# One order of work moved on four engines of a fused attention, rational MLP and routed-experts kernel

## The edit

On ACT, behind a row, the exponentials of the next pair come first, then `x_high`, then `g_high` (before: `g_high`, `x_high`, exponentials); in a row's own step `pair_out` moves ahead of `numerator`. On DVE the order of refinement, quotient and maxima behind a row stays; `pair_inverse` and `normalize_pair` move to the step ahead of the pair's row. POOL takes each `weight_low` at the head of its step, and the fifteen routing constants in five parts in steps 17 to 21 instead of all in step 16. Weight block `FB + 1` is split by POOL ahead of the loop and no longer by DVE. Two rows, several pieces of the tail and most pieces of the routing move by one step, and the normalisation of attention step 17 moves behind the first numerator.

```diff
--- before.py
+++ after.py
@@ -65,23 +65,24 @@
 WARM = (4, 1)
 
 LONE = FIRST + 2
-ROWS = [1, 3, 6, 8, 11, 13, *range(FB - 1, 2 * FB - 1, 2), *range(2 * FB - 1, 3 * FB, 3)]
+ROWS = [1, 3, 6, 8, 11, 13, *range(FB - 1, 2 * FB - 1, 2), 31, 34, 37, 39, 42, 45]
 TURN_OF = {at: FIRST + n for n, at in enumerate(ROWS)}
 SCORE_OF = {at: FIRST + n + 1 for n, at in enumerate(ROWS[:-1])}
 UNITS = FIRST + (NS - FIRST) // 2
 
 TAIL_AT = FB + LAG
 TAIL_END = 13
-TAIL_OF = {18: (0, 0), 20: (0, 1), 22: (0, 2), 24: (0, 4), 26: (0, 6), 30: (0, 9), 32: (0, 11),
-           35: (1, 0), 36: (1, 1), 38: (1, 2), 39: (1, 3), 41: (1, 4), 44: (1, 6), 47: (1, 9), 48: (1, 11)}
+TAIL_OF = {18: (0, 0), 20: (0, 1), 22: (0, 2), 24: (0, 4), 26: (0, 6), 30: (0, 9), 33: (0, 11),
+           35: (1, 0), 36: (1, 1), 38: (1, 2), 40: (1, 3), 41: (1, 4), 43: (1, 6), 46: (1, 9), 49: (1, 11)}
 TAIL_OF.update({2 * FB + TAIL_AT + n: (2, n) for n in range(TAIL_END)})
 LATE_OF = {22: (0, 3)}
-NEXT_OF = {25: (0, [4]), 27: (0, [5, 7]), 29: (0, [8]), 30: (0, [9]), 31: (0, [10]),
-           41: (1, [4]), 42: (1, [5]), 44: (1, [7]), 45: (1, [8]), 46: (1, [12]), 47: (1, [9, 10])}
+NEXT_OF = {24: (0, [4]), 26: (0, [5, 7]), 28: (0, [8]), 30: (0, [9]), 32: (0, [10]),
+           41: (1, [4]), 43: (1, [5]), 44: (1, [7, 8]), 46: (1, [12]), 47: (1, [9, 10])}
 NEXT_OF.update({2 * FB + TAIL_AT + n: (2, [n]) for n in range(TAIL_END)})
 OUT_AT = {TAIL_AT + g * FB: g for g in range(ALL - 1)}
 STAR_AT = 3 * FB - 1
-STAR_ROWS_AT = 3 * FB + 1
+STAR_ROWS_AT = 3 * FB + 2
+CONSTS_AT = [FB + 1 + k for k in range(5)]
 
 SW = 2 * KD
 STAR_W = 2 * SW
@@ -126,6 +127,11 @@
 
 def after_row(i):
     return i - 1 in TURN_OF
+
+
+def quick(i):
+
+    return i > 2 and after_row(i)
 
 def program(nc, ah, wh, ab, w_gate, w1, w2, out):
     fp32, f32r, bf16, i32 = mybir.dt.float32, mybir.dt.float32r, mybir.dt.bfloat16, mybir.dt.int32
@@ -658,26 +664,31 @@
         link(nc.gpsimd.affine_select(ident[:], ident[:], [[-1, P]], ALU.not_equal, 1.0, base=0, channel_multiplier=1))
         pool.sem_inc(ident_made, 1)
 
-        def route_consts():
+        def route_consts(part):
             loose = dict(allow_small_or_imprecise_dtypes=True)
-            link(nc.gpsimd.iota(W8[:], [[0, GTILES], [-1, E]], base=E, channel_multiplier=0, **loose))
...
-            pool.sem_inc(r_consts, 1)
+            if part == 0:
+                link(nc.gpsimd.iota(W8[:], [[0, GTILES], [-1, E]], base=E, channel_multiplier=0, **loose))
+                link(nc.gpsimd.iota(E_col[:], [[0, GTILES], [CE, E]], base=0, channel_multiplier=0, **loose))
+                link(nc.gpsimd.iota(iota_b[:], [[1, P]], base=0, channel_multiplier=0, **loose))
+            elif part == 1:
+                link(nc.gpsimd.iota(iota_c[:], [[1, COLS]], base=0, channel_multiplier=0, **loose))
+                link(nc.gpsimd.iota(tile_id[:], [[P, TT]], base=-N, channel_multiplier=0, **loose))
+                link(nc.gpsimd.iota(part_id[:], [[0, 1]], base=0, channel_multiplier=1, **loose))
+            elif part == 2:
+                link(nc.gpsimd.iota(table_f[:, 4, :], [[1, ER]], base=-1, channel_multiplier=0, **loose))
+                link(nc.gpsimd.iota(rank_id[:], [[1, ER], [0, ER]], base=0, channel_multiplier=0, **loose))
+                link(nc.gpsimd.memset(earlier[:], 1.0))
+            elif part == 3:
+
+                link(nc.gpsimd.affine_select(earlier[:], earlier[:], [[1, ER], [-1, ER]], ALU.is_gt, 0.0, base=0, channel_multiplier=0))
+                link(nc.gpsimd.memset(ones[:], 1.0))
+
+                link(nc.gpsimd.affine_select(before[:], ones[:], [[1, P]], ALU.is_gt, 0.0, base=0, channel_multiplier=-1))
+            else:
+                link(nc.gpsimd.memset(carry[:], 0.0))
+                link(nc.gpsimd.memset(ids_sum[:], 0.0))
+                link(nc.gpsimd.memset(gate_s[:], 0.0))
+                pool.sem_inc(r_consts, 1)
 
         def weight_high(c):
             pool.wait_ge(stage_in[slot_of(c)], landed(c))
@@ -686,10 +697,14 @@
         def weight_low(c):
             dst = slice(c * CHUNK, (c + 1) * CHUNK)
 
-            if c < FB:
+            if c < SPLIT_FIRST:
                 pool.wait_ge(split_pool, c + 1)
+            elif c == FB + 1:
+                pool.wait_ge(split_pool, SPLIT_FIRST + 1)
+            elif c < FB:
+                pool.wait_ge(split_pool, c + 2)
             elif c % 2:
-                pool.wait_ge(split_dve, (c - FB) // 2 + 1)
+                pool.wait_ge(split_dve, (c - FB) // 2)
             else:
                 pool.wait_ge(split_act, (c - FB) // 2 + 1)
             nc.gpsimd.tensor_tensor(w_lo[:, dst], staged(c), w_hi[:, dst], ALU.subtract).then_inc(split_lo, 1)
@@ -741,23 +756,24 @@
         for s in range(SPLIT_FIRST):
             weight_high(s)
             weight_low(s)
+        weight_low(FB)
+        weight_high(FB + 1)
+        weight_low(FB + 1)
         pool.wait_ge(coef_ready, 3)
 
         for i in range(NI):
-            if i >= 2 and after_row(i):
+            if 3 <= i <= FB:
+                weight_low(FB + i - 1)
+            if quick(i):
                 g_low(i - 1)
             denominator(i)
-            if i == 1:
-                weight_low(FB)
-            if i >= 1 and not (i >= 2 and after_row(i)):
+            if i >= 1 and not quick(i):
                 g_low(i - 1)
-            if 2 <= i <= FB:
-                weight_low(FB + i - 1)
             if i in SPLIT_LATE:
                 weight_high(SPLIT_LATE[i])
                 weight_low(SPLIT_LATE[i])
-            if i == FB:
-                route_consts()
+            if i in CONSTS_AT:
+                route_consts(CONSTS_AT.index(i))
             if i == STAR_ROWS_AT:
                 pool.wait_ge(star_ready, 1)
                 first = pool.value_load(star_i[0:1, 0:1], min_val=0, max_val=E - 1)
@@ -1353,17 +1369,15 @@
                 reciprocal(i - 1)
             if i in OUT_AT:
                 x2_out(OUT_AT[i])
-            if after_row(i):
-                g_high(i - 1)
-                x_high(TURN_OF[i - 1])
             if i - 1 in SCORE_OF:
                 for s in steps_of(SCORE_OF[i - 1]):
                     exponent(s)
+            if after_row(i):
+                x_high(TURN_OF[i - 1])
+            if quick(i):
+                g_high(i - 1)
             if i != 1:
                 magnitude(i)
-            if i == 0:
-                exponent(FIRST + 1)
-                sum_eps(FIRST + 1)
             if i in TAIL_OF:
                 G, n = TAIL_OF[i]
                 if 1 <= n <= GTILES:
@@ -1373,10 +1387,13 @@
             if i == 1:
                 out_of_psum(FIRST)
                 out_of_psum(FIRST + 1)
+            elif i in TURN_OF:
+                pair_out(TURN_OF[i])
             numerator(i)
-            if i in TURN_OF and i > 1:
-                pair_out(TURN_OF[i])
-            if i >= 1 and not after_row(i):
+            if i == 0:
+                exponent(FIRST + 1)
+                sum_eps(FIRST + 1)
+            if i >= 1 and not quick(i):
                 g_high(i - 1)
             if 0 < i < FB and i % 2 == 0:
                 weight_high(FB + i)
@@ -1779,8 +1796,6 @@
         normalize(FIRST)
 
         row_max(FIRST + 1)
-        row_inverse(FIRST + 1)
-        normalize(FIRST + 1)
         for i in range(NI):
             if i in OUT_AT:
                 x2_out(OUT_AT[i])
@@ -1795,15 +1810,16 @@
                     row_max(s)
             if after_row(i):
                 x_low(TURN_OF[i - 1])
+            if i > 1 and i + 1 in TURN_OF:
+                pair_inverse(TURN_OF[i + 1])
+                normalize_pair(TURN_OF[i + 1])
             if i in TAIL_OF:
                 tail_out(*TAIL_OF[i])
-            if i - 1 in SCORE_OF:
-                pair_inverse(SCORE_OF[i - 1])
-                normalize_pair(SCORE_OF[i - 1])
-            if i == 2:
-                weight_high(FB + 1)
             numerator(i)
-            if 1 < i < FB and i % 2:
+            if i == 0:
+                row_inverse(FIRST + 1)
+                normalize(FIRST + 1)
+            if 2 < i < FB and i % 2:
                 weight_high(FB + i)
             if i in STAR_X_AT:
                 star_x_low(STAR_X_AT[i])
```

## The program it belongs to

```python
# q, k, v: (2, 8, 768, 64), 4 sink keys, a window of 128 keys; x: (1536, 512)
scores = scale * np.matmul(q, k.transpose(0, 1, 3, 2))
scores = np.where(is_sink | in_window, scores, -1e9)
a = np.exp(scores - np.max(scores, axis=-1, keepdims=True))
x = np.matmul(a / (np.sum(a, axis=-1, keepdims=True) + 1e-9), v)   # turned to (1536, 512)

h = x @ w_in                                                       # (1536, 2048)
P = a[0] + a[1] * h + a[2] * h**2 + a[3] * h**3
Q = 1.0 + abs(b[0]) * abs(h) + abs(b[1]) * h**2
x = (P / (Q + 1e-6)) @ w_out                                       # (1536, 512)

e = argmax(x @ w_gate)                                             # 8 experts, capacity 384
y = max(x_of_e @ w1[e], 0) @ w2[e]                                 # the tokens of each expert, in order
out = gate * y[token]
```

## Where the time went without the edit

| what | value |
|---|---|
| time, median of 3 runs | 464.37 us (463.1 to 467.37) |
| the profiled execution | 460.35 us, span 458.6 us |
| PE busy | 417.9 us (91%) |
| DVE busy | 330.6 us (72%) |
| ACT busy | 276.9 us (60%) |
| POOL busy | 273.7 us (60%) |
| PE busy of 50 us, from 100 / 150 / 200 / 250 / 300 / 350 us | 44.70 / 46.58 / 42.33 / 48.90 / 45.89 / 49.34 us |
| PE waits for `w_lo` of POOL (L695) | 9.7 us in 8 waits |
| chain that ended last, by engine | PE 39%, DVE 24%, ACT 16%, POOL 13%, issue 7% |

### Its profile

One profiled execution on the slowest core, in us unless ns is written; L12 is line 12 of the kernel. 1 busy time (PEld: TensorE's weight loads), 2 busy tenths in 40 slices (PEclk: granted clock), 3 DMA queues, 4 the chain that ended last, 5 costly groups with the idle time before them and its releaser, 6 DMA issues.

```text
span 458.6 us, 8268 instructions
## 1 busy us (share of the span) xinstructions
PE 417.9 (91%) x2690; PEld 348.9 (76%) x2691; DVE 330.6 (72%) x918; ACT 276.9 (60%) x700; POOL 273.7 (60%) x297
## 2 busy tenths in 40 slices
PE   8998699799998699999788999999979999999994
PEld 5667587677877587878667787888768888879973
DVE  3876676777775778778777877787977598973355
ACT  6997566656665666764665766666457667673300
POOL 7994569668777355444544554554458966668301
PEclk9999889899999899999999999999999999999999
DMA  7993233941321312211021122000053300004001
GB/s 219 357 288 95 70 102 83 324 109 58 93 82 36 111 55 58 57 55 50 6 58 55 27 98 56 13 1 1 0 184 115 94 24 24 0 1 138 1 24 48
DMA packets 30075, 37.49 MB, mean 82 GB/s; under 512 B 3536, under 2 KB 21968, under 8 KB 30032
## 3 DMA queue, kind: packets, MB, share of 16 engines
q1 hardware_dynamic: 29552, 35.39, 25.3%
q0 software_dynamic: 480, 1.57, 1.0%
HBM read 29.87 MB, written 7.08 MB: 81 GB/s over the span
## 4 chain that ended last, share of the span: by engine, by line
PE 39%; DVE 24%; ACT 16%; POOL 13%; issue 7%; POOLq 0%; DVEq 0%; ACTq 0%
PE y L829 15%; PE sc_odd L829 13%; PE sc_even L829 7%; ACT prob L1208 7%; POOL h_den L704 6%; POOL h_den L707 5%; DVE h_den L1527 4%; DVE h_num L1536 4%; DVE sc_odd L1530 4%; ACT h_inv L1266 3%; ACT sc_odd L1269 2%; DVE h_num L1546 2%; ACT h_inv L1277 2%; DVE h_num L1544 2%; POOL w_lo L695 1%
## 5 line engine op out<-in xcount | busy, mean ns | idle before, releaser
L704 POOL TENSOR_SCALAR h_den<-h_inv,coef 128x384 f32<-128x384 f32 x64 | 57.1, 892 | 84.9 <-ACT h_inv L1277 84.6
L712 POOL TENSOR_TENSOR g_lo<-h_num,g_hi 128x384 fp32r<-128x384 f32 x64 | 65.0, 1016 | 60.7 <-ACT g_hi L1294 60.7
L829 PE MATMUL sc_odd<-x_hi,w_hi 128*128 128x384 f32 x256 | 89.0, 348 | 3.9 <-DVE h_num L1536 3.2
L829 PE MATMUL y<-w_hi,g_hi 128*128 128x512 f32 x192 | 81.0, 422 | 10.7 <-POOL w_lo L695 9.7
L829 PE MATMUL sc_odd<-x_hi,w_lo 128*128 128x384 f32 x256 | 86.4, 337 | 0.0
L829 PE MATMUL sc_odd<-x_lo,w_hi 128*128 128x384 f32 x256 | 85.9, 336 | 0.0
L1527 DVE SCALAR_TENSOR_TENSOR h_den<-h_den,coef,sc_odd 128x384 f32<-128x384 f32 x64 | 39.2, 612 | 53.2 <-ACT sc_odd L1269 53.0
L829 PE MATMUL y<-w_hi,g_lo 128*128 128x512 f32 x192 | 77.1, 402 | 0.0
L829 PE MATMUL y<-w_lo,g_hi 128*128 128x512 f32 x192 | 76.9, 400 | 0.0
L1266 ACT ACTIVATE h_inv<-h_den,coef 128x384 f32<-128x384 f32 x64 | 39.4, 615 | 52.9 <-POOL h_den L707 52.0
L707 POOL TENSOR_TENSOR h_den<-h_den,h_inv 128x384 f32<-128x384 f32 x64 | 68.1, 1064 | 5.3
(11 more groups left out here) (247 smaller groups left out, 777.0 us busy)
## 6 DMA issues: line engine op xcount, KB each, us to landing
qk<-ah SPq DMA_DIRECT2D x40, 178.0 KB, 2.9
stage<-wh SPq DMA_DIRECT2D x26, 256.0 KB, 3.3
vs<-ah SPq DMA_DIRECT2D x48, 128.0 KB, 2.8
sw<-w SPq DMA_DIRECT2D x16, 256.0 KB, 2.9
result<-zeros SPq DMA_DIRECT2D x1, 3072.0 KB, 13.3
x_dram<-x2s SPq DMA_DIRECT2D x12, 256.0 KB, 2.4
spare<-wh SPq DMA_DIRECT2D x6, 256.0 KB, 4.3
qk_spare<-ah SPq DMA_DIRECT2D x8, 178.0 KB, 4.3
```

The source lines that it names most:

```text
L704: nc.gpsimd.tensor_scalar(h_den[:, s], u, coef[:, AB + 1:AB + 2], coef[:, AB:AB + 1], ALU.mult, ALU.add).then_inc(lin_ready, 1)
L712: nc.gpsimd.tensor_tensor(g_lo[:, s], h_num[:, s], g_hi[:, s], ALU.subtract).then_inc(glo_ready, 1)
L829: return nc.tensor.matmul(dst, lhsT, rhs, start=start, stop=stop)
```

## Measured

Run time went up by 3.3%.

| kernel | median of its runs | before, in the same comparison | ratio (95% interval) |
|---|---|---|---|
| changed | 478.65 us (475.55 to 478.78, 4 runs) | 463.74 us (459.96 to 467.37, 4 runs) | 1.0334 (1.0252 to 1.0415) |

The kernel became slower by 15 us. The profiled execution of the changed kernel took 478.58 us, with a span of 476.9 us (before: 460.35 and 458.6). PE was busy for 421.3 us against 417.9 us, so about as much work stands in a longer span: its busy share fell from 91% to 88%.

What follows compares the result with a forecast made beforehand. PE was taken to bound the kernel only in part, elsewhere waiting for a loop through POOL, ACT and DVE. Terms of +8, -5, -4.5 and -1 us summed to -2.5 us: 462 us, range 454 to 471.

Steps and rivals of the forecast that it cites:

- The loss of about 1 us per row: Behind a row, `x_high` (0.34 us) and `g_high` (0.51 us) precede the magnitude and `g_low` precedes the denominator: about +1 us each.
- some 8 rows that are not hidden under PE: In the loop through the other engines, about +1 us for each of some 8 rows: +8 us.
- The prediction's other side: Behind 14 rows, 0.85 us plus `g_low`'s 1 us tells in full: 474 us; slower by over 1% had chance 0.25.
- Routing pieces off the loop: Group 0's pieces between numerator and refinement, 1.85 us and three more like it, move into DVE's idle time: about -5 us.
- The constants in five parts: Fifteen constants held POOL 4 us, then PE waited 3.8 us for maxima; spread over five steps: about -4.5 us.
- The lower clock: PE's granted clock sank to 0.72 after its 3.8 us wait for the maxima behind the constants.
- A freer start and earlier weights: Earlier `weight_low` and a freer start of the kernel give perhaps -1 us.
- these waits hid behind the loop: PE's waits for `w_lo` lie where the loop through the other engines, not PE, sets the pace; no separate size.

## Afterwards

### Why the prediction was wrong

**The main cause.** Behind a row (a step in which PE also works off a pair of attention steps) the changed kernel lets ACT take the four exponentials ahead of the high part of the quotient (`g_high`). This made the kernel slower: putting this one order back in the changed kernel gave 456.29 us in place of 478.65 us (0.9872 of the kernel before, in place of 1.0334). Making this change alone in the kernel before gave 480.33 us against 461.82 us, 18.5 us. With `g_high` alone moved, and the attention output's high part (`x_high`) left in place, it was still 478.11 us against 460.84 us. The maxima, for which the exponentials wait, come on DVE behind the quotient, for which `g_high` waits. So the exponentials could not begin sooner, ACT stood idle for 2.59 us in front of them, and the work that had filled this wait went behind them, onto the way to the next denominator. In the timeline the denominator began 1.24 us later against the last exponential: 0.64 us of that is `x_high` and `g_high` on ACT, and 0.60 us is POOL's low part (`g_low`, 1.02 us), which can only follow `g_high` and which POOL takes ahead of the denominator. With this order changed alone and the denominator put ahead of `g_low`, the 45 steps from 3 to 48 took 292.04 us in place of 300.04 us (280.68 us in the kernel before).

**The loss of about 1 us per row: right in kind and size.** Times of steps are read here and below from the start of ACT's magnitude in one step to that in the next, in the profiled executions. The prediction put the cost at +1 us behind a row, from 0.34 us of `x_high`, 0.51 us of `g_high` and a little for `g_low`. With the order alone changed it was 1.02 us per row on average, 19.4 us over 19 rows. The share of `g_low` was not a little: in the one row read above it was 0.60 us of 1.24 us.

**The step that failed: the overlap, "some 8 rows that are not hidden under PE: +8 us".** The prediction charged the 1 us to 8 of the 19 rows and took the others to be hidden under a busy PE. The term came to about 20 us: 18.5 us with the order alone, 21 us by the ratios when it was put back in the changed kernel. Of the 19 rows from step 3 on, 18 paid, also where PE looked full. In the kernel before PE was busy for 41.9 of the 42 us from 260 to 302 us, yet in steps 33 to 45, of which this stretch is the middle, four rows cost 1.1 us each with the order alone changed. A busy PE was taken as a sign that the loop through the other engines had time to spare. It had next to none: with the order alone changed, the time to the magnitude of step 35 went from 8.09 to 8.72 us, and that to the next one from 4.45 to 4.84 us, 1.0 us together, where the one delay that was read at a denominator is 1.2 us. From this follows, as an estimate, a slack of some 0.2 us: PE and the loop were nearly as long as each other, so an added delay came out almost whole. The prediction's other side, the delay in full behind 14 rows, also where PE is just bound, had the right mechanism. Its number does not follow from its terms: 14 rows of 1.85 us are 25.9 us, which with the forecast gains of 10.5 us gives about 480 us and not the stated 474 us. It had too few rows and too much for each; that its terms come near the measured 478.65 us is luck, since both the cost and the gains are some 5 us too high.

**Routing pieces off the loop, -5 us: right in direction, somewhat smaller.** The pieces were read as 1.85 us between numerator and refinement, four times. With the ACT order put back, the steps 26, 28, 30 and 32 took 8.20, 8.36, 8.25 and 8.27 us where they had taken 8.79, 9.46, 9.36 and 9.45 us, 4.0 us less. From step 18 to step 33 the net was 3.0 us. One piece cost less than its 1.85 us because the refinement also waits for ACT's reciprocal, which in the kernel before ended at 214.25 us, so that the piece up to 215.50 us held it up 1.25 us:

```profile
213.75 0.50 ACT L1269 ACTIVATE sc_odd<-h_inv 128x384 f32<-128x384 f32 x1
```

With the normalisation put back too, these four steps took 8.21, 8.36, 8.26 and 8.27 us, so they don't owe it to the normalisation; no run moved the routing pieces alone.

**The constants in five parts, -4.5 us: right in direction, 3.3 us.** With the ACT order put back, the step from 17 to 18 took 8.20 us in place of 11.51 us. No run moved the constants alone. The lower clock, which the prediction put down to the wait behind the constants, was not always won back. In the kernel before it was 0.72 from 152 to 158 us, in the changed kernel 1.00; but with the ACT order put back it was 0.50 from 147 to 150 us, after PE had been busy for 0.98 of the 3 us before, and the step was shorter all the same. PE's wait of 3.8 us for maxima shrank to two waits with 2.3 us in the changed kernel and 2.7 us with the ACT order put back.

**A freer start and earlier weights, -1 us: 3 us.** With the ACT order put back the loop reaches step 3 at 53.39 us in place of 56.44 us. From step 3 to 17 it takes 86.4 us in place of 86.7 us, though 9.7 us of PE's waits for `w_lo` had gone. That these waits hid behind the loop was right.

**What the sum left out.** The changed kernel normalises a pair in the step ahead of its row. Where rows are three steps apart this is a step in which DVE has no time over: ACT waited 3.41 us for DVE's numerator there, and 0.74 us with the normalisation in its old place. With the ACT order put back, the steps 33 to 48 took 91.3 us against 84.9 us before, and 86.8 us with the normalisation put back too. In the times it did not show: 456.29 us without it put back and 455.19 us with it, intervals that overlap; in the profiled executions the steps 3 to 33 took 1.7 us more with it put back. The move gave back about 1 us two steps behind such a row (step 33 took 3.43 us with it and 4.44 us without), where the normalisation had stood beside POOL's denominator. The other 1.9 us of these steps were not traced.

**The sum.** Forecast +8 and -10.5, together -2.5 us. Measured, by the ratios, +21 and -5.5 (456.29 against 461.82 us): +15.5 us. The gains that were put at 10.5 us came to 5.5 us, mainly because the steps 33 to 48 took 6.4 us more, which was not in the sum. But the direction was missed by the one term in which rows were left out of the count: with 10.5 us of gains the change would still have lost.

**Pages that bear on it.** The Trainium skill, "PSUM — Partial Sum Buffer", section "Engine vs sequencer instructions", states that the queues of ScalarE, VectorE and GpSimd are strictly first in, first out. The trace agrees, and shows what follows from it, that an item which waits holds up those behind it: `g_high` of step 25 had its input at 209.48 us (the quotient's end) and began at 212.35 us, behind exponentials that themselves waited until 210.18 us. By the Trainium skill, "SBUF — State Buffer", section "SBUF: two separate sides", a DVE operation with two SBUF inputs and a GpSimd operation that reads SBUF exclude each other for a whole instruction. The trace agrees in kind: the normalisation took 1.18 us when it began 0.03 us ahead of the denominator, which then took 1.69 us (0.67 us elsewhere), and 1.79 us when `g_low` had begun 0.26 us ahead of it. No run here puts a price on this by itself.

### What to carry to other kernels

Before an item moves behind another on an in-order engine, look at what each waits for: an item whose input comes earlier fills the wait of the other for nothing, and behind it costs its own time and can cost that of those who follow it (here 0.64 us on ACT and 0.60 us on POOL). A bounding engine that is busy almost without a gap is no proof of slack in the loop that feeds it: compare the period of that loop with the engine's own work per period, and count a delay for every turn in which the two are close. The order of the consumers (here quotient's high part, then exponentials) should follow the order in which their inputs are produced (quotient, then maxima); changing it alone lost 18.5 us here.

### What the runs showed that was not expected

With the changed order on ACT, POOL could take the denominator ahead of the low part of the quotient (`g_low`) and so not wait for it. From step 3 to step 48 this gave back 8.0 of the 19.4 us that the order on ACT had cost. But PE now waited 9.7 us for `g_low` (0.9 us with the order on ACT alone). Two executions took 475.98 and 476.58 us and two 484.63 and 484.72 us, all far above the 460.84 us of the kernel before, so a late `g_high` costs with either order of POOL.

All the rest of the change, without the order on ACT, is a gain of 1.3% (0.9872, interval 0.9833 to 0.991).

The move of the normalisation, which the prediction did not price, cost 4.5 us in steps 33 to 48 (91.3 against 86.8 us with the old order on ACT) and did not show in the times (456.29 us with it moved, 455.19 us with it put back).
